# One kernel of linear attention, routed experts and a max-of-three MLP: dot products by matmul, ordered loads, tables by doubling, routing moved forward

### What does this kernel compute?

```python
def attn(r, k, v, w, u):              # B, H, S, D = 4, 8, 768, 48
    for t in range(S):
        cur = einsum('bhd,bhe->bhde', u * k[t], v[t])
        y[t] = einsum('bhd,bhde->bhe', r[t], state + cur)
        state = w * state + einsum('bhd,bhe->bhde', k[t], v[t])

def moe(x, w_gate, w1, w2):           # 3072 tokens, 384 wide, 8 experts, 1024 hidden
    # all (token, expert) logits in falling order; a token goes to the first expert
    # that still has room (384 places each)
    out[mask_e] = maximum(x[mask_e] @ w1[e], 0) @ w2[e]

def moe2(x, w1, w2, w3, w_out):       # 384 -> 768 (three branches) -> 384
    return maximum(maximum(x @ w1, x @ w2), x @ w3) @ w_out
```

### Which lines change?

1. A unit comes in three transfers: `rk` (r and k with head pairs on the partitions; both halves of the partitions) and `kv` (k and v, time on the partitions). r with time on the partitions is no longer loaded. There are eight buffers (Q) in place of four; the transfers of the first eight wait for the unit two before to have landed, later ones for the buffers' readers.
2. The term with u: POOL multiplies the scaled r and k (`prod`), PE multiplies that by a table `uw` (u times w; 8 small matmuls), ACT copies the result, POOL multiplies by v. The reduction on DVE and one of POOL's products go.
3. The tables of powers come from seven doublings in place of eight scans. r and k are scaled by one DVE instruction of 1024 columns in place of two of 512.
4. `raw`, the buffer of the expert weights, now shares its place with the attention's buffers: w1 of expert 0 is loaded after the last row is stored, w2 after the first gather is issued.
5. The loops of the attention are unrolled. Seven of the twelve low parts of the shared weights are made in other places.
6. `PLAN` starts one group earlier; the first eight operations of a routing (`begin`) run before the low parts of w2, at the end of the expert before. The first group of an expert waits for its inputs part by part.
7. The eight dummy matmuls (`fill_warm`) behind each sum of the first routing are gone, and fewer are at the start of the kernel.

```diff
-PLAN = {1: ("count", 0), 2: ("digit", 0), 3: ("count", 1), 4: ("digit", 1), 6: ("count", 2), 7: ("digit", 2),
+PLAN = {0: ("count", 0), 1: ("digit", 0), 2: ("count", 1), 3: ("digit", 1), 5: ("count", 2), 6: ("digit", 2),
         8: ("count", 3), 9: ("digit", 3), 10: ("count", 4), 11: ("digit", 4), 13: ("count", 5), 14: ("digit", 5),
-        15: ("rows", 0), 17: ("before", 0), 22: ("tiles", 0)}
+        16: ("rows", 0), 18: ("before", 0), 22: ("tiles", 0)}
...
+            def load(u):
+                q = u % Q
                 for par in range(2):
                     rows = slice(64 * par, 64 * par + D)
+                    sp.dma_start(rk[q][rows].rearrange("p two n t -> p (two n t)"), rk_d[u, par]).then_inc(s_in[q], 16)
+                sp.dma_start(kv[q][:].rearrange("p two h d -> p (two h d)"), kv_d[u]).then_inc(s_in[q], 16)
...
+            for u in range(NU):
+                if u < Q:
...
+                    if u >= 2:
+                        sp.wait_ge(s_in[u - 2], 48)
+                else:
+                    sp.wait_ge(s_yps, u - Q + 1)
+                    sp.wait_ge(s_stps, u - Q + 1)
+                    sp.wait_ge(s_dv, u - Q + 1)
+                load(u)
...
+            def products(u):
+                q = u % Q
+                pool.wait_ge(s_in[q], 48 * (u // Q + 1))
+                g.tensor_tensor(kv[q][:, 0], kv[q][:, 0], npow[:], ALU.mult).then_inc(s_knsc, 1)
+                pool.wait_ge(s_scaled, u + 1)
...
+                g.tensor_tensor(prod[u % 2][:], rk[q][:, 0], rk[q][:, 1], ALU.mult).then_inc(s_prod, 1)
...
+            def scale(u):
+                q = u % Q
+                dve.wait_ge(s_in[q], 48 * (u // Q + 1))
+                v.tensor_tensor(rk[q][:], rk[q][:], rkpow[:], ALU.mult).then_inc(s_scaled, 1)
...
+            for k in range(7):
+                m = 1 << k
+                order.step(v.tensor_tensor(tables[:, :, m:2 * m], tables[:, :, 0:m],
+                                           powers[:, k].rearrange("p two n -> p (two n)").unsqueeze(2)
+                                           .broadcast_to([ROWS, 2 * NP, m]), ALU.mult))
...
-                v.tensor_reduce(dot[b % 2][:], rn[b][:], AX.X, ALU.add).then_inc(s_dot, 1)
...
+            def dots(u):
+                pe.wait_ge(s_prod, u + 1)
...
+                for n in range(NP):
+                    for half in range(2):
+                        ts = slice(64 * half, 64 * half + 64)
+                        mm = pe.matmul(bank[ts, 7, 2 * n:2 * n + 2], prod[u % 2][:, n, ts], uw[:, n, :],
+                                       start=True, stop=True, skip_group_check=True)
+                mm.then_inc(s_dot, 1)
...
                 sums(0, *PLAN[slot_], marks=FIRST_MARK)
-                fill_warm(8)
...
-                pe.wait_ge(s_lo, lo0)
-                pe.wait_ge(s_w1lo, e * 3 + 3)
                 for f in range(KF):
                     bank_free(H0 + f)
                     for k in range(KX):
+                        if f == 0:
+                            pe.wait_ge(s_lo, e * 20 + (k + 1))
+                            pe.wait_ge(s_w1lo, e * 3 + (k + 1))
```

More of the change, by code:

```diff
@@ L34 @@
 NP = H // 2
+Q = 8
 ROWS = P
@@ L194, in build @@
         given_m = [at(f"given_m{i}", [P, KX * G], F32, lo_at[i]) for i in range(4)]
+        early = place[0]
         raw = [sb(f"raw{i}", [P, KX * F]) for i in range(2)]
-        shared = place[0]
         xg = sb("xg", [P, CT, X])
@@ L208, in build @@
         top = place[0]
-        place[0] = shared
+        place[0] = early
         later = sb("later", [P, P])
         zeros = sb("zeros", [P, P])
[L213 to L217, removed]
+        rk = [sb(f"rk{i}", [ROWS, 2, NP, P]) for i in range(Q)]
+        kv = [sb(f"kv{i}", [P, 2, H, D]) for i in range(Q)]
+        prod = [sb(f"prod{i}", [ROWS, NP, P]) for i in range(2)]
+        dotv = [sb(f"dotv{i}", [P, H, D]) for i in range(2)]
         att = [sb(f"att{i}", [P, 2, NP, P]) for i in range(2)]
         kturn = sb("kturn", [ROWS, NP, P])
-        rpow = sb("rpow", [ROWS, NP, P])
-        kpow = sb("kpow", [ROWS, NP, P])
+        rkpow = sb("rkpow", [ROWS, 2, NP, P])
         npow = sb("npow", [P, H, D])
-        un = sb("un", [P, H, D])
+        ut = sb("ut", [ROWS, NP])
+        uw = sb("uw", [ROWS, NP, 2])
         fade = sb("fade", [ROWS, NP, D])
@@ L233, in build @@
         xd = nc.dram_tensor("x_rows", [N, X], F32, kind="Internal").ap()
-        s_in = [sem(f"unit_in{i}") for i in range(B)]
+        s_in = [sem(f"unit_in{i}") for i in range(Q)]
         s_const = sem("const_in")
@@ L266, in build @@
         s_ids = sem("ids_ready")
-        s_min = sem("shared_weights_in")
+        s_min = [sem(f"shared_weights_in{i}") for i in range(4)]
         s_wide = [sem(f"expert_weights_in{i}") for i in range(2)]
@@ L333, in _ @@
             order = Count(pool, s_pool)
-            g.memset(wt[:], 1.0).then_inc(s_gap, 1)
+            order.inc(g.memset(uw[:], 0.0))
+            order.inc(g.memset(ut[:], 0.0))
+            pool.wait_ge(s_pool, order.at)
+            g.memset(powers[:, 0, :, :], 1.0).then_inc(s_gap, 1)
             pool.wait_ge(s_gap, 1)
-            for b in range(B):
-                g.memset(rt[b][:], 0.0).then_inc(s_gap, 1)
+            for q in range(3):
+                g.memset(rk[q][:, 0], 0.0).then_inc(s_gap, 1)
             g.memset(zeros[:], 0.0).then_inc(s_zero, 1)
@@ L366, in _, with dot_v @@
             g.memset(ones[:], 1.0).then_inc(s_set, 1)
[L368 to L376, removed]
+            def products(u):
[3 more added lines that the diff above has]
+                pool.wait_ge(s_scaled, u + 1)
+                if u >= 2:
+                    pool.wait_ge(s_dot, u - 1)
+                g.tensor_tensor(prod[u % 2][:], rk[q][:, 0], rk[q][:, 1], ALU.mult).then_inc(s_prod, 1)
+            def dot_v(u):
+                pool.wait_ge(s_dotc, u + 1)
+                if u >= 2:
+                    pool.wait_ge(s_y, u - 1)
+                g.tensor_tensor(dotv[u % 2][:], kv[u % Q][:, 1], dot[u % 2][:].unsqueeze(2).broadcast_to([P, H, D]),
                                 ALU.mult).then_inc(s_dv, 1)
-            pool.wait_ge(s_const, 32)
             pool.wait_ge(s_npow, 2)
[L382 to L401, removed]
+            for n in range(NU + 1):
+                if n < NU:
+                    products(n)
+                if n >= 1:
+                    dot_v(n - 1)
             def load_weights(e, i):
@@ L419, in _, with gather_first @@
                 pool.wait_ge(s_stored[q], 16 * (NU // 2))
+            load_weights(0, 0)
+            def gather_first():
+                pool.sem_inc(s_seen, 1)
+                for j in range(CT):
+                    g.indirect_dma_start(out=xg[:, j, :], out_offset=None, in_=xd,
+                                         in_offset=bass.IndirectOffsetOnAxis(ap=ids[:, j:j + 1], axis=0),
+                                         bounds_check=N - 1, oob_is_err=False).then_inc(s_gath, 16)
             def gather(e, n):
@@ L445, in _ @@
             pool.wait_ge(s_ids, 4)
-            gather(0, 1)
+            gather_first()
+            load_weights(0, 1)
             with pool.Fori(0, E - 1) as e:
@@ L486, in hi_m @@
                 if i == 0:
-                    act.wait_ge(s_min, 16 * (n + 1))
+                    act.wait_ge(s_min[n], 16)
                 cols = slice(i * SL, (i + 1) * SL)
                 a.activation(flat((*mh, moh)[n])[:, cols], given_m[n][:, cols], ACT.Copy).then_inc(s_mhi, 1)
-            def step(c, b, n):
-                u = c * B + b
+            def dots(u):
+                act.wait_ge(s_dot, u + 1)
+                if u >= 2:
+                    act.wait_ge(s_dv, u - 1)
+                a.copy(dot[u % 2][:], bank[:, 7, 0:E]).then_inc(s_dotc, 1)
+            act.wait_ge(s_zero, 1)
+            for q in range(3, Q):
+                a.copy(rk[q][:].rearrange("p two n t -> p (two n) t"),
+                       zeros[:].unsqueeze(1).broadcast_to([ROWS, 2 * NP, P])).then_inc(s_gapq, 1)
+            act.wait_ge(s_tabT, 1)
+            turned_tab = bank[:, 2, 0:NP * ROWS].rearrange("p (n r) -> p n r", r=ROWS)
+            for par in range(2):
+                a.copy(npow[:].rearrange("p (n two) d -> p n two d", two=2)[:, :, par, :],
+                       turned_tab[:, :, 64 * par:64 * par + D]).then_inc(s_npow, 1)
+            for n in range(NU + 3):
+                if 2 <= n < NU - B + 2:
+                    block_state(n - 2, (n - 2) % B)
+                if 1 <= n < NU + 1:
+                    dots(n - 1)
                 if n >= 3:
-                    logits(u - 3)
-                if 2 <= n < NU - B + 2:
-                    block_state(u - 2, (b - 2) % B)
+                    logits(n - 3)
                 if 2 <= n < NU + 2:
-                    rows(u - 2, b % 2)
-            for n in range(NU + 3):
-                step(n // B, n % B, n)
+                    rows(n - 2, n % 2)
                 m, i = divmod(n - (2 * B + 1), B)
```

(157 more changed lines are left out.)

169 lines of the change are left out of this document (59 added, 110 removed).

### What did one profiled run look like?

How to read it: one execution, slowest core, us unless ns; L and a number is a source line. 1 busy time by engine, 2 the same in 40 slices (tenths; PEclk the granted TensorE clock), 3 DMA queues, 4 the chain that set the end, 5 groups by cost and what they waited for, 6 DMA issues and landing times.

```text
span 757.6 us, 16258 instructions
## 1 busy us (share of the span) xinstructions
PE 684.9 (90%) x6239; PEld 652.0 (86%) x6239; DVE 485.8 (64%) x1143; ACT 191.5 (25%) x381; POOL 194.1 (26%) x209
## 2 busy tenths in 40 slices
PE   6687877876699999999999999999999999999995
PEld 5577766766689998998899899989988999999995
DVE  7778687867766576667577665776675774254130
ACT  0122233210411431152125214311521252153111
POOL 6868767801201120122032012201220222002001
PEclk9999899975899999999999999999999999999999
DMA  8587788402301300410040014004100414000000
GB/s 207 165 267 221 207 277 251 148 22 79 120 1 57 143 32 0 166 31 31 0 187 31 10 38 160 31 0 166 31 31 0 180 38 181 29 1 31 1 1 31
DMA packets 28030, 68.28 MB, mean 90 GB/s; under 512 B 4704, under 2 KB 17888, under 8 KB 25952
## 3 DMA queue, kind: packets, MB, share of 16 engines
q1 hardware_dynamic: 19168, 28.53, 13.0%
q0 software_dynamic: 5376, 34.61, 12.3%
q10 hardware_dynamic: 3456, 4.72, 1.8%
HBM read 58.41 MB, written 9.44 MB: 90 GB/s over the span
## 4 chain that ended last, share of the span: by engine, by line
PE 70%; POOL 11%; DVE 7%; issue 6%; DMA 3%; ACT 1%; SPq 1%; POOLq 0%; DVEq 0%; ACTq 0%
PE bank L1123 22%; PE bank L1125 21%; PE bank L1124 21%; POOL rn L370 3%; POOL rn L372 3%; POOL kn L371 2%; DMA vn<-in_vn 2%; POOL rn L376 2%; PE bank L1082 2%; PE bank L1119 1%; DVE count L720 1%; PE bank L1110 1%; DVE above L706 1%; ACT hh L525 1%; PE bank L1089 1%
## 5 line engine op out<-in xcount | busy, mean ns | idle before, releaser
L409 POOL DMA_INDIRECT raw<-in_w,w_row x16 | 16.6, 1035 | 251.1 <-DVE w_row L771 180.4
L440 POOL DMA_INDIRECT out<-ot,idsc x24 | 30.5, 1273 | 187.3 <-ACT ot L551 185.1
L1123 PE MATMUL bank<-xh,w1h 128*128 128x384 f32 x192 | 67.9, 354 | 0.0
L1123 PE MATMUL bank<-hh,w2h 128*128 128x384 f32 x192 | 67.1, 350 | 0.0
L1125 PE MATMUL bank<-xh,w1l 128*128 128x384 f32 x192 | 65.3, 340 | 0.0
L1124 PE MATMUL bank<-xl,w1h 128*128 128x384 f32 x192 | 65.2, 340 | 0.0
L1125 PE MATMUL bank<-hh,w2l 128*128 128x384 f32 x192 | 64.7, 337 | 0.0
L1124 PE MATMUL bank<-hl,w2h 128*128 128x384 f32 x192 | 64.6, 336 | 0.0
L533 ACT ACTIVATE tmp_a<-bank 128x384 f32<-128x384 f32 x48 | 23.6, 492 | 149.6 <-PE bank L1125 149.6
L873 DVE TENSOR_TENSOR hl<-tmp_c,hh 128x384 fp32r<-128x384 f32 x48 | 26.8, 558 | 53.4 <-ACT hh L536 53.4
L977 PE MATMUL bank<-rt,kt 64*128 64x128 f32 x384 | 30.4, 302 | 32.4 <-DVE kt L583 28.5
(11 more groups left out here) (182 smaller groups left out, 1836.7 us busy)
## 6 DMA issues: line engine op xcount, KB each, us to landing
rt<-in_rt SPq DMA_DIRECT2D x48, 96.0 KB, 2.7
kt<-in_kt SPq DMA_DIRECT2D x48, 96.0 KB, 3.0
rn<-in_rn SPq DMA_DIRECT2D x24, 192.0 KB, 3.4
kn<-in_kn SPq DMA_DIRECT2D x24, 192.0 KB, 3.6
vn<-in_vn SPq DMA_DIRECT2D x24, 192.0 KB, 4.7
x_rows<-ysb ACTq DMA_DIRECT2D x24, 192.0 KB, 3.7
given_m<-in_m SPq DMA_DIRECT2D x3, 1152.0 KB, 7.6
given_m<-in_m_out SPq DMA_DIRECT2D x1, 1152.0 KB, 8.1
```

Source lines behind the costliest of these rows:

```text
L409: g.indirect_dma_start(out=raw[i][:], out_offset=None, in_=(w1_d, w2_d)[i], in_offset=bass.IndirectOffsetOnAxis(ap=w_row[:, 0:1], axis=0), ...
L440: g.indirect_dma_start(out=out_d, out_offset=bass.IndirectOffsetOnAxis(ap=idsc[:, j:j + 1], axis=0), in_=ot[:, j, :], in_offset=None, boun ...
L1123: pe.matmul(out, wh_, ah, start=first, stop=False)
```

### What were the times without the change?

| | |
|---|---|
| median of 3 runs | 760.85 us (760.58 to 762.19) |
| profiled execution | 759.31 us, its span 757.6 us |
| PE busy | 684.9 us (90%), 6239 matmuls |
| DVE / POOL / ACT busy | 485.8 / 194.1 / 191.5 us |
| bytes by DMA | 68.28 MB, mean 90 GB/s |
| last scores of the attention (chain of waits) | 147.8 us |
| first gather landed (chain of waits) | 198.2 us |

### What happened to the run time?

Run time went down by 3.9%.

The changed kernel took 733.05 us (median of 4 runs, 729.22 to 734.73) against 761.52 us; the ratio is 0.9609, 95% interval 0.9558 to 0.9661. It is the fastest of the four, so sums made from the two traces come out about 2 us larger than the difference of the medians.

A forecast was written before the change was run, and what follows sets the result against it. The prediction took late loads and the loop between engines to pace the attention, and PE to bound the experts. Gains of 15 + 1 + 2 - 2 + 6 = 22 us gave 739 us, range 726 to 751.

The forecast's parts named there:

- the experts': Experts: PE busy 452 of 470 us, so only 18 idle us can be won; earlier routing and part-by-part waits gain 6 us.
- the start's: Start of the kernel: the tables by doubling and the early scores give about 1 us.
- a third could go: Experts: earlier routing and waits part by part should close a third of PE's 18 idle us, 6 us.
- The distance between units: Attention: the pace goes from about 5.6 to 5.0 us per unit, saving 0.6 x 24, about 15 us.
- late loads and the loop between the engines: Attention: no engine is full, POOL waits 12.6 us for loads, so these two set the pace of about 5.6 us.
- Its need per unit: Attention: PE was estimated to need 4.6 us per unit, with eight small matmuls added.
- DVE's need: Attention: DVE was estimated to need 4.5 us per unit, its reduction taken out.
- the dummies: First routing: the eight dummies delay each digit by 0.3 to 0.4 us, so dropping them gains 2 us in all.
- the clock would not suffer: First routing: the clock is at 0.50 although the dummies run, so dropping them loses little before the gather.
- a low clock at the first expert: First expert: without the dummies it may start at the low level for longer; 2 us given back.
- The late w2: First expert: loading w2 late and starting the second routing earlier about cancel.

### Why was the prediction right, and which terms were off?

The change made the kernel 28.5 us faster (761.52 to 733.05 us), and the forecast was 22 us faster. Direction and stages were right. Of the terms, the experts' and the start's were far too small, and the gather's was missing.

**The main cause, in two parts.** One part is the routing inside the experts, 12.6 us between the second and the seventh expert's transposes: five intervals of 67.14 us in place of 69.66. Shown directly: with DVE again serving a count after the eviction and the rows sum again one group behind the last digit, nothing else changed, the interval was 69.54 us and the kernel 13 us slower than the changed one (ratio to before 0.978 in place of 0.961). The other part is the attention, 16.5 us to its last score matmul: 4.4 us by an earlier start and 12.1 us by a shorter distance between units (5.86 to 5.33 us). PE no longer stands before the scores of a unit until DVE has scaled its k, which took 28.5 us of its time before. That the wait is gone is read from the traces; which piece of the change took it away was not tested by a run of its own.

**The experts: 6 us were forecast, 12.6 came.** The forecast read the idle 18 us of PE in 470 us and guessed that a third could go. That guess is the term that was off most, twice over: about 10 of the 18 us lay behind the last matmul, where this change acts on nothing, and of the rest all went. Idle time also understates the gaps, as a matmul counts as busy for 0.34 us while the next one could start after 0.17. The gaps could have been read one by one: per expert two digits of 0.74 and 0.75 us, one of 0.20 and the rows sum with 0.79, 2.5 us, each a wait for DVE. Between a count and its digit PE has one group of nine large matmuls, about 1.6 us (0.173 us each). DVE's work from the count to the flag takes about 1.3 us (189.59 to 190.91 us in the trace after) and fits into that only when the eviction, 0.56 us, isn't ahead of it. That is why the order of two DVE instructions is worth 1.7 us an expert, by these gaps, and one more group before the rows sum 0.8: PE was the only limit there, so each of its gaps was time.

**The distance between units: a gain of 0.6 us was forecast for each (15 us), 0.5 came (12.1 us).** The cause given was late loads and the loop between the engines, read from POOL's wait for loads. The size was nearly right, but the wait that fell most, PE's, was not read, and the order of DVE's work has no term. From the first to the last score matmul PE had 102.2 us of busy time and 32.6 us of idle time before, 111.8 and 10.9 after: 21.7 us of idle time went and 9.6 us of busy time came, mostly by the eight small matmuls of each unit (0.43 us in the chain of waits, about 10 us in 24 units). Of the idle time before, 28.5 us stood in 18 waits for the scaling of k. One such turn of the loop (start, us; DVE and the scores on PE alone):

```profile
113.33 1.16 PE L977 MATMUL bank<-rt,kt 64*128 64x128 f32 x16 [1.08 <-DVE kt L583]
...
114.52 1.29 DVE L625 TENSOR_TENSOR att<-bank,later 128x512 f32<-128x512 f32 x2 [0.78 <-PE bank L977]
...
115.73 0.54 DVE L630 TENSOR_REDUCE dot<-rn 128x8 f32<-128x384 f32 x1
...
116.19 1.32 DVE L582 TENSOR_TENSOR rt<-rt,rpow 128x512 f32<-128x512 f32 x1
...
117.44 1.48 DVE L583 TENSOR_TENSOR kt<-kt,kpow 128x512 f32<-128x512 f32 x1
...
118.97 1.16 PE L977 MATMUL bank<-rt,kt 64*128 64x128 f32 x16 [1.20 <-DVE kt L583]
```

DVE masks a unit's scores, reduces, scales the next unit, and only then can PE make that unit's scores: 5.64 us, in which DVE did not wait for a load. The changed program scales a unit ahead:

```diff
-                if n is None or B <= n < NU:
-                    scale(c, b)
...
+                if 1 <= n < NU - 1:
+                    scale(n + 1)
```

So the scaling that starts at 115.79 us in the changed kernel is for the scores at 123.13 us, two units after those at 113.46 us, and PE waits for no scaling after the second unit. Late loads had their part in it: five of the 18 waits, 16.1 of the 28.5 us, came right behind a wait of DVE for a load, and these waits of DVE make up 11.4 us. The other 13 are 12.3 us, and of DVE's waits for loads only 0.4 us lies before one of them. POOL is a further candidate: the chain of waits before the change runs from 60 to 150 us mostly over POOL's four products (46% of it) and the loads (14%), and there are three products now.

The runs on buffers and bytes don't decide the shares, because all of them keep the scaling a unit ahead. Four buffers in the changed kernel brought back a wait of 32.1 us for loads on DVE and cost about 5 us, with an interval that overlaps the changed kernel's a little; yet PE waited for no scaling from 15 to 135 us. 192 KB more for each unit cost 6 us, and no engine waited for a unit's load in that stretch; PE stood 12.8 us there without a wait that the profile shows, in place of 5.3. Both together made the distance 6.02 us, longer than before the change, with 44.7 us of waits for loads on DVE, and cost about 10 us by the ratios (0.975 in place of 0.961); but PE's longest waits were for a copy on ACT, which had waited for shared weights. So fewer bytes are worth something and more buffers seem to be, and neither run brings back what PE waited for before. The spare product and reduction, as work alone, cost nothing that can be seen (ratio 0.961, as without). What stays open is the share of the scaling a unit ahead, of POOL's shorter chain, of the one instruction in place of two (1.22 us in place of 1.06 and 1.44), of the reduction that left the loop (0.54 us), of the loads and of the unrolled loops, none of which was put back alone but the buffers and the bytes.

The Trainium skill, "DMA: Bandwidth & Descriptors", section "Rules for kernel authors", advises to issue a DMA early and wait for it late. This trace agrees: with four buffers DVE waited 32.1 us for loads, with eight its list of waits has only these rows (15 to 135 us, changed kernel):

```profile
DVE att L644 <- PE bank L973: 21.9, 20, 2.3
DVE ysb L638 <- PE bank L997: 15.8, 15, 2.7
DVE ysb L638 <- DMA x_rows<-ysb: 8.3, 3, 4.0
```

Once the waits were gone, the distance was PE's own. Its need per unit was forecast as 4.6 us; the starts of the scores at 113.46, 118.30 and 123.13 us in the chain of waits, with PE 29.90 of 30 us busy, say 4.83. DVE's need was forecast as 4.5 us and came to 3.1 by the mean times of its three instructions (two masks of 0.69 us, 1.22, 0.56), as one scaling of 1024 columns took half the time of two of 512.

One thing is worse in the changed attention. PE stands three times, 5.3 us in all, in the middle of a group of matmuls, where the program has no wait (the longest, 2.75 us, after 3 of the 12 records of a unit's gate matmuls, at 38.8 us). Before the change there is no such stop from 15 to 135 us. The loops are unrolled now, and from 15 to 135 us the profile counts 21 transfers of instructions in place of 6; whether PE stood for these isn't shown.

**The start: 1 us was forecast, 4.4 came.** The first score matmul moved from 13.9 to 9.5 us. The forecast had the shorter tables and the early scores at 1 us together. The tables alone gave about 1 us: the first scaled unit was ready at 10.5 us before and at 9.5 us after. The rest is the order of the PE program. Before, the first scores stood behind the transposes of the table, which waited for DVE's `kturn` until 11.36 us, and behind 18 more warming transposes, to 13.9 us; the change puts the scores ahead of both, and they start at 9.54 us.

**The first routing: a gain of 2 us was forecast for the dummies, 1.5 was measured.** With the dummies alone put back, the stretch from the first reduction of the logits to the tile sums took 29.0 us; without them it took 27.4 or 27.5 in all six traces. That the clock would not suffer in it was right too: 0.50 in its last 20 us with and without them. The 2 us that the forecast gave back for a low clock at the first expert can't be seen: from the first to the second transposes it took 68.3 us with the dummies and 66.8 to 68.1 without.

**The late w2: forecast as a draw with the earlier start of the routing; the first expert lost 1.8 us.** From the first to the second transposes it took 66.3 us before the change and 68.1 after; the other kernels with the late w2 and the new routing took 66.8 to 68.3. PE stands 4.63 us at one digit, since w2 lands 8 us after its issue at 176.9 us and DVE takes its low parts first. The two errors at the first expert, 2 us for a clock cost that can't be seen and 1.8 us for w2, nearly cancelled in the sum, which is luck.

**Missing: the gather, 2.4 us.** The first gather uses the token numbers directly; before, POOL first copied them into a table of their own (`idg`, 0.85 us, and 0.88 us of wait behind it). From the tile sums to the transposes it took 8.8 us in place of 11.2. The forecast had no term for it. It had none either for the end of the attention, which took 0.9 us longer from the last scores to the first reduction of the logits.

### What carries over to other kernels?

Where one engine is the limit, list its gaps one by one with what ended them, and ask for each whether an instruction of the other engine stands ahead of the one that is waited for; a share of the idle time is no estimate. For a stage in which no engine is full, read what the engine with the most work waits for, here PE for DVE's scaling, and ask whether that work could be done a unit ahead; a wait for loads on another engine (POOL's, here) says less about the pace. Fewer bytes helped by 6 us here, and deeper buffers by about 5 us, with an interval that doesn't exclude no effect. Dummy matmuls are worth their place only if the granted clock shows it.

### What was not expected of the hardware?

- The granted clock stayed at 0.50 (of the two levels, 1.2 GHz) in the first routing though PE had instructions under way for 8.81 of 10 us; 72 of the 126 matmuls were sums of 8 columns, 48 were dummies of 128 columns, all in bf16. A high busy share in the profile did not come with the high level here.
- Three kernels with the very same attention (the changed one, the one with the old routing in the experts, the one with the dummies put back) had their first reduction of the logits at 142.5, 143.8 and 146.5 us. PE's stops without a wait that the profile shows were 5.3, 8.3 and 9.7 us in them (15 to 135 us), and rise in the same order. So effects of 3 us in the attention can't be read from one trace.
- One product over 128 x 384 elements on POOL took 0.87 us for the spare one, and 1.32 us where one operand is broadcast over 48 elements.
